# Adding the first pass's partial sums to the stored tokens with accumulating transfers

## What was changed

The store of the partial sums no longer goes to an array of its own: it adds `o_sb` to what `u_d` already holds. It therefore waits for `u_stored`. In pass 1 one load for each tile brings the sum; the array `part_d`, the buffer `partial`, the adds on VectorE and their semaphores are gone.

```diff
--- before.py
+++ after.py
@@ -313,8 +313,6 @@
             after += [("drain", 4 * (b - 1)), ("drain", 4 * (b - 1) + 1)]
         elif s == 1:
             before += [("drain", 4 * (b - 1) + 2), ("drain", 4 * (b - 1) + 3)]
-    if b >= NB and s == 2 and k < UNITS:
-        before += [("add_part", 4 * b + j) for j in range(4)]
     steps = []
     if 0 < k <= UNITS:
         steps += [("c21", k - 1), ("l21", k - 1)]
@@ -423,7 +421,6 @@
         u_items = put("u_items", [P, 10, 2, 2, NW], F32R, end["c2"])
         assert place["u_items"] + 16 * NW <= place["vg_h"] and end["u_items"] <= place["ws_h"]
         raw = put("raw", [P, 4, 4, KC, HB], F32, place["ws_h"])
-        partial = put("partial", [P, 4, DM], F32, place["ws_h"])
         t1_sb = put("t1_sb", [P, 2, NW], F32, end["raw"])
         t2_sb = put("t2_sb", [P, 2, NW], F32, end["t1_sb"])
         xu = put("xu", [P, 4, DM], F32, end["t2_sb"])
@@ -460,7 +457,6 @@
 
         u_d = nc.dram_tensor("u_d", (NT, P, DM), F32, kind="Internal").ap()
         blocks_d = nc.dram_tensor("blocks_d", (4, P, 4, KC * HB), F32, kind="Internal").ap()
-        part_d = nc.dram_tensor("part_d", (NT, P, DM), F32, kind="Internal").ap()
         items_d = nc.dram_tensor("items_d", (NB, ITEMS, P, 2, 2, NW), F32, kind="Internal").ap()
 
         def item(b, e):
@@ -502,7 +498,7 @@
             c1_added c1_rounded c1_ready c2_rounded c2_ready
             lr_done u_ready u_blocked turned turned_out combined item_hi item_lo
             round_done evicted uu_done cc_done c21_done h11_done hcc_done h21_done l11_done lcc_done l21_done
-            ch2_done last_done drained_0 part_added drained_1""".split()
+            ch2_done last_done drained_0 drained_1""".split()
         sm = {n: sem(n) for n in names}
         y_stored = [sem(f"y_stored{n}") for n in range(3)]
         y_last_stored = [sem(f"y_last_stored{n}") for n in range(3)]
@@ -516,7 +512,6 @@
         u_spilled = [sem(f"u_spilled{n}") for n in range(4)]
         u_stored = [sem(f"u_stored{n}") for n in range(4)]
         part_stored = [sem(f"part_stored{n}") for n in range(4)]
-        part_landed = [sem(f"part_landed{n}") for n in range(4)]
         item_stored = [sem(f"item_stored{n}") for n in range(ITEMS)]
         item_landed = [[sem(f"item_landed{side}_{n}") for n in range(4)] for side in range(2)]
         out_stored = [sem(f"out_stored{n}") for n in range(4)]
@@ -530,7 +525,7 @@
          c1_added, c1_rounded, c1_ready, c2_rounded, c2_ready,
          lr_done, u_ready, u_blocked, turned, turned_out, combined, item_hi, item_lo,
          round_done, evicted, uu_done, cc_done, c21_done, h11_done, hcc_done, h21_done, l11_done, lcc_done, l21_done,
-         ch2_done, last_done, drained_0, part_added, drained_1) = [sm[n] for n in names]
+         ch2_done, last_done, drained_0, drained_1) = [sm[n] for n in names]
 
         block = ctx.enter_context(nc.Block())
 
@@ -834,7 +829,8 @@
 
             def store_part(b, j):
                 pool.wait_ge(drained_0, 4 * b + j + 1)
-                pool.dma_start(part_d[4 * b + j], o_sb[:, j]).then_inc(part_stored[j], 16)
+                pool.wait_ge(u_stored[j], 16 * (b + 1))
+                pool.dma_start(u_d[4 * b + j], o_sb[:, j], accum_op=ALU.add).then_inc(part_stored[j], 16)
 
             def load_part(b, j):
                 n = b - NB
@@ -846,7 +842,6 @@
                     pool.wait_ge(drained_1, 4 * (n - 1) + j + 1)
                 pool.wait_ge(part_stored[j], 16 * (n + 1))
                 pool.dma_start(xu[:, j], u_d[4 * n + j]).then_inc(u_landed[j], 16)
-                pool.dma_start(partial[:, j], part_d[4 * n + j]).then_inc(part_landed[j], 16)
 
             combine_c1(0)
             combine_c1(1)
@@ -1322,14 +1317,9 @@
                         z_round(*a)
                     elif step == "w_ch2":
                         w_ch2(a)
-                    elif step == "add_part":
+                    elif step == "drain":
                         n, j = a // 4 - NB, a % 4
                         dve.wait_ge(u_landed[j], 16 * (n + 1))
-                        dve.wait_ge(part_landed[j], 16 * (n + 1))
-                        nc.vector.tensor_tensor(xu[:, j], xu[:, j], partial[:, j], ALU.add).then_inc(part_added, 1)
-                    elif step == "drain":
-                        n, j = a // 4 - NB, a % 4
-                        dve.wait_ge(part_added, 4 * n + j + 1)
                         if a // 4 == 2 * NB - 1 and j >= 2:
                             dve.wait_ge(out_stored[j], 16 * n)
                             for part, (tile, cols) in enumerate(LAST_PARTS):
```

## What the kernel has to compute

```python
def _moe2_ref(x, U, V, w_ch1, w_ch2):
    xt = x.transpose(0, 2, 1)
    h = xt @ U @ V
    u = x + h.transpose(0, 2, 1)
    ch = np.maximum(u @ w_ch1, 0.0) @ w_ch2
    return (u + ch).astype(np.float32)
```

## Where the time went without the edit

| | before |
|---|---|
| time, median of 3 runs | 1287.35 us (1286.35 to 1287.48) |
| time of the profiled execution | 1286.72 us |
| its span in the profile | 1285.0 us |
| TensorE busy | 1267.7 us, 99% of the span |
| VectorE, ScalarE, GpSimd busy | 731.7, 585.0, 253.3 us |
| stores `part_d<-o_sb` | 36 of 256 KB, 3.3 us to landing (median) |
| loads `xu<-u_d` and `partial<-part_d` | 36 and 36 of 256 KB, 7.3 and 8.1 us to landing (medians) |
| adds `xu<-xu,partial` on VectorE | 36, 685 ns each (median) |
| all transfers | 199.80 MB, 155 GB/s in the mean |
| the queue that GpSimd issues to | 35.40 MB, its packets took 7.6% of the 16 engines' span |
| first and last issue of a store to `part_d` | 552.5 and 923.9 us |
| first and last issue of a load of `partial` | 900.6 and 1249.1 us |

### One profiled run, no edit

The page is one execution under the profiler, slowest core; times in us unless marked ns, Lnnn a source line. Parts: engine busy times, 40 slices in busy tenths (PEclk is TensorE's granted clock), DMA queues, the critical chain, the costliest instruction groups (busy, mean ns, idle before and its releaser), DMA issues.

```text
span 1285.0 us, 25107 instructions
## 1 busy us (share of the span) xinstructions
PE 1267.7 (99%) x9583; PEld 1137.0 (88%) x9583; DVE 731.7 (57%) x1269; ACT 585.0 (46%) x1227; POOL 253.3 (20%) x333
## 2 busy tenths in 40 slices
PE   6999999999999999999999999999999999999998
PEld 5899889889988998899898899999999999999997
DVE  7868547844864567866656655444643344334434
ACT  4545534643563436645544544444533333333332
POOL 5403111210311256300000000007711011101110
PEclk9999999999999999999999999999999999999999
DMA  9233403421240348567666756545642455235521
GB/s 319 74 99 90 142 1 91 115 92 42 80 131 10 101 145 313 193 219 237 227 215 224 242 179 208 197 180 194 233 169 87 171 213 195 84 149 213 211 90 45
DMA packets 128269, 199.80 MB, mean 155 GB/s; under 512 B 49120, under 2 KB 72032, under 8 KB 127904
## 3 DMA queue, kind: packets, MB, share of 16 engines
q1 hardware_dynamic: 117360, 162.88, 37.7%
q0 software_dynamic: 10800, 35.40, 7.6%
HBM read 120.11 MB, written 78.12 MB: 154 GB/s over the span
## 4 chain that ended last, share of the span: by engine, by line
PE 95%; DVE 1%; DMA 1%; ACT 1%; SPq 1%; issue 1%; DVEq 0%; ACTq 0%
PE ps L1366 21%; PE ps L1367 20%; PE ps L1368 20%; PE ps L1568 9%; PE ps L1567 9%; PE ps L1566 9%; PE ps L1383 2%; PE ps L1410 1%; DMA qk_in<-in_qkv 1%; PE ps L1476 1%; PE ps L1477 1%; PE ps L1521 1%; PE ps L1522 1%; PE ps L1545 0%; SPq L560 0%
## 5 line engine op out<-in xcount | busy, mean ns | idle before, releaser
L1568 PE MATMUL ps<-u_items,c1w 128*128 128x256 f32 x848 | 240.0, 283 | 0.0
L1567 PE MATMUL ps<-u_items,c1w 128*128 128x256 f32 x848 | 239.8, 283 | 0.0
L1566 PE MATMUL ps<-u_items,c1w 128*128 128x256 f32 x848 | 239.1, 282 | 0.2 <-DVE u_items L1284 0.2
L1366 PE MATMUL ps<-c,hid 128*128 128x512 f32 x576 | 227.7, 395 | 0.0
L1367 PE MATMUL ps<-c,hid 128*128 128x512 f32 x576 | 227.3, 395 | 0.0
L1368 PE MATMUL ps<-c,hid 128*128 128x512 f32 x576 | 224.2, 389 | 0.0
L1292 DVE TENSOR_TENSOR prods<-prods 128x512 f32<-128x512 f32 x72 | 51.2, 711 | 258.8 <-ACT prods L1081 258.8
L1566 PEld LDWEIGHTS ps<-u_items,c1w 128*128 128x128 f32 x848 | 161.7, 191 | 11.4 <-DVE u_items L1284 0.8
L1567 PEld LDWEIGHTS ps<-u_items,c1w 128*128 128x128 f32 x848 | 161.7, 191 | 9.5
L1568 PEld LDWEIGHTS ps<-u_items,c1w 128*128 128x128 f32 x848 | 161.7, 191 | 0.0
L1368 PEld LDWEIGHTS ps<-c,hid 128*128 128x128 f32 x576 | 108.3, 188 | 24.8
(11 more groups left out here) (152 smaller groups left out, 2796.1 us busy)
## 6 DMA issues: line engine op xcount, KB each, us to landing
items_d<-u_items SPq DMA_DIRECT2D x63, 512.0 KB, 3.4
u_items<-items_d SPq DMA_DIRECT2D x43, 512.0 KB, 8.9
qk_in<-in_qkv SPq DMA_DIRECT2D x36, 512.0 KB, 3.8
late_items<-items_d SPq DMA_DIRECT2D x20, 512.0 KB, 12.2
zx_raw<-x SPq DMA_DIRECT2D x36, 256.0 KB, 3.2
xu<-x SPq DMA_DIRECT2D x36, 256.0 KB, 3.6
u_d<-xu SPq DMA_DIRECT2D x36, 256.0 KB, 3.6
part_d<-o_sb POOLq DMA_DIRECT2D x36, 256.0 KB, 3.3
```

The costliest lines, as they stand in the source:

```text
L1366: nc.tensor.matmul(outs, lh, rh, start=first, stop=False)
L1566: nc.tensor.matmul(o, hi, u[:, 0, c], start=first and c == 0, stop=False, skip_group_check=True)
L1567: nc.tensor.matmul(o, hi, u[:, 1, c], start=False, stop=False, skip_group_check=True)
L1568: last = nc.tensor.matmul(o, lo, u[:, 0, c], start=False, stop=stop and c == 1, skip_group_check=True)
```

## Expected

The prediction took TensorE alone to bound the kernel where the change acts. Removed work, heavier stores, new wait and unchanged tail summed to 0 us, giving 1287.3 us, with a range from 1285 to 1290 us.

## Measured

The edit hardly moved the run time (+0.21%).

The changed kernel takes 1289.53 us (median of 20 runs, 1287.89 to 1292.23), the kernel before 1287.37 us (20 runs, 1285.26 to 1289.3). The ratio is 1.0021 with a 95% interval of [1.0014, 1.0028]: it is slower by 2.2 us. The profiled executions differ a little more, 1287.9 against 1285.0 us of span.

A forecast was written before the change was run, and what follows sets the result against it.

The forecast's parts named there:

- What bounds the kernel: Where the change acts, TensorE alone: busy all 40.00 us of a 40 us stretch in both passes, related waits under 2 us.
- The removed work: 36 VectorE adds (24.7 us) and 36 loads of 256 KB taken away: off the path, worth 0 us.
- The new wait for the stored tokens: The accumulating stores' added wait for the stored tokens: met long before, so no time added.
- the tail: The stretch after the last matmul: keeps its last adds and stores, so no time changes.
- The price of the accumulating store: A read and an addition added to each of 36 stores: even landing in 13 us they stay off the path, 0 us.
- The way to the other side: Stores occupy transfer engines, delaying transposed tokens; 1 us reaching TensorE in each of seven blocks gives 1294 us; slower chance 0.09.
- within 0.2%: Whole kernel: the time stays within 0.2% of the kernel before, chance 0.88.

## Looking back

### Why the prediction was wrong

The measured cause: an accumulating store of 256 KB takes 27.4 us of the 16 transfer engines' time where a plain one takes 11.4 to 11.9 us, and these stores are issued just when the transfers are under way that TensorE's next work hangs on. With the 36 stores made plain and all else of the change kept, the kernel took 1286.78 us, like the kernel before (ratio 1.0001 [0.9992, 1.001]); with the change it took 1289.53 against 1287.37 us (1.0021 [1.0014, 1.0028]). With the accumulating stores issued some 27 us later in each of the first seven blocks, behind those transfers, and in the eighth behind the first reloaded weights, all of them still made, it took 1287.21 us, against 1286.64 us of the kernel before on the same chip (1.0004 [0.9995, 1.0013]), and TensorE was busy for all 375 us from the first store to the last.

- **What bounds the kernel.** The prediction said that TensorE alone does, busy for all 40 us of a 40 us stretch, with waits from this part of under 2 us in all (the trace's rows sum to 2.0). For the kernel before that is right, and it is why the gain is nothing: what the change takes from VectorE (23.5 us) and from the transfers of pass 1 was never waited for. The kernel with all 36 stores made plain has these savings without the cost, and is not measurably faster.
- **The removed work, worth 0 us.** Right within what that run can tell, from 1.0 us less to 1.3 us more than the kernel before. In pass 1, where this work was removed, the two kernels keep step from slot to slot.
- **The new wait for the stored tokens, and the tail.** Right within the same interval: neither shows in the time of the kernel with plain stores, and TensorE has no wait from there.
- **The price of the accumulating store, put at 0 us. This is the step that failed.** The prediction asked when the store's own landing is needed, and found some 40 us of room. That part was right: the store lands in 6.5 us in the median and 10.3 us at most, and nobody waits for it. But it took the room of the store for the room of everything beside it. With the accumulating stores the transfer engines' share between the first store and the last (552 to 927 us) rose from 0.62 to 0.69. A tile of transposed tokens on its way through memory (`blocks_d<-u_blocks`) took 5.9 us instead of 3.3 to be stored. The `w_ch1` weights that are reloaded between the two passes reached GpSimd 2.6 us later, earlier delay set aside. These two had little slack: TensorE lost 2.2 us of busy time in the 375 us (372.80 against 375.00). A kernel that issued two plain stores for each accumulating one lost as much, 1289.3 us (1.0021 [1.0012, 1.003]), so more transfer work in that place is enough for it, without any accumulation.
- **The way to the other side.** The prediction named the delay of the transposed tokens, and gave it 1 us in each of seven blocks, 1294 us, and a chance of slower of 0.09. The mechanism was the right one and the size was not: the profile shows it at two of the seven blocks, with 0.6 and 1.0 us, and with 0.47 us in all in the profile of a kernel that had the same stores there. Both are blocks in whose slots (quarters of a block) TensorE also works on the low-rank products of `x`, whose operand ScalarE splits behind the tokens it waits for. The second place, the reload of `w_ch1` at the change of passes, where 1.5 us were lost in the profile, the prediction did not see, though GpSimd waits 8.5 us for that reload in the trace of the kernel before. With only the four stores at that place made plain the profile loses nothing there, and the kernel took 1288.06 us against 1286.89 (1.0008 [0.9999, 1.0017]). That interval also holds the 1.9 us that would be left if all 36 stores cost the same, so the times do not give this place's part of the 2.2 us.
- **The range.** 1289.5 us lies inside 1285 to 1290, but the most likely value was too low by 2.2 us, and "within 0.2%", given a chance of 0.88, was missed by a hair: the ratio is 1.0021, with an interval on both sides of 1.002. That the range held is luck, since no term of the sum stood for this loss, and the same stores in another place cost 7.5 us.

The traces agree with the Trainium skill, DMA: Bandwidth & Descriptors, section "Issuing engines are not separate DMA queues": transfers that different engines issue run on the same 16 DMA engines and interleave. Here a store that SyncE issued took 5.9 instead of 3.3 us beside GpSimd's accumulating stores, and 3.6 us with those made plain, although the two stand in queues of their own.

What stays open: why an accumulating store takes the engines that long (the read of its destination, the addition or the smaller packets) was not taken apart. Nor was it shown whether the delay of the others comes from time on the engines or from traffic to memory, as both rose in each kernel that lost.

### What to carry to other kernels

When a transfer is made heavier, its own deadline is only half of the question. List the transfers that are in flight beside it, and for each ask who waits for its landing and with how little slack; a mean share of 0.62 hides such places, and a TensorE without gaps does not show how near the next one is. A heavy transfer with a late deadline belongs where nobody waits for another one. The same 36 stores cost 2.2 us where the change put them, 7.5 us when they were issued some 16 us later in their blocks, just ahead of a gather of transposed tokens (7.4 instead of 2.1 us to land), and nothing measurable when issued some 10 us later still. Only a look at the chain of transfers told which.

### What the hardware showed that I had not expected

- From the packets of the profile, an accumulating store of 256 KB to HBM goes as 128 packets of 2048 bytes with a mean of 214 ns in the changed kernel, 27.4 us of one engine; a plain one from the same queue goes as 64 packets of 4096 bytes with 178 to 186 ns, 11.4 to 11.9 us.
- GpSimd's records of issuing an accumulating store last 1078 ns in the mean (857 to 1884), those of a plain one 545 ns. The records of stores issued back to back overlap: two accumulating stores keep GpSimd 1.74 us, two plain ones 1.07 us.
- The bytes do not show the accumulation. The page gives 110.67 MB read from HBM after and 120.11 before, exactly the 36 loads less, and 78.12 MB written in both. The stores must read what they add to, so this counter leaves that out. The share of the engines' time shows it (0.73 against 0.62 at 212 GB/s in both), so with accumulating transfers GB/s is no measure of how full the engines are.
